# Two layers of a feed-forward network: VectorE rounds the layer-two gate, ScalarE empties the first bank

**Profile.** The page is one execution under the profiler, slowest core; times in us unless marked ns, Lnnn a source line. Parts: engine busy times, 40 slices in busy tenths (PEclk is TensorE's granted clock), DMA queues, the critical chain, the costliest instruction groups (busy, mean ns, idle before and its releaser), DMA issues.

```text
span 1017.3 us, 22411 instructions
## 1 busy us (share of the span) xinstructions
PE 1011.2 (99%) x9256; PEld 934.8 (92%) x9256; DVE 799.6 (79%) x931; ACT 805.1 (79%) x932; POOL 188.9 (19%) x139
## 2 busy tenths in 40 slices
PE   9999999999999999999999999999999999999998
PEld 8999999999999999888888888888889999988887
DVE  7978777787989867878798876787788987586766
ACT  8887778888877768888978777878797776788785
POOL 0020014333200002443310000334330000033331
PEclk9999999999999999999999999999999999999999
DMA  6521000001000000000100000000101000000000
GB/s 166 141 57 25 1 1 1 17 17 32 17 17 17 18 1 1 15 4 17 32 17 16 17 17 2 1 17 10 25 16 33 2 1 2 1 2 16 17 6 27
DMA packets 23829, 21.47 MB, mean 21 GB/s; under 512 B 6704, under 2 KB 18608, under 8 KB 23728
## 3 DMA queue, kind: packets, MB, share of 16 engines
q1 hardware_dynamic: 23424, 19.64, 7.4%
q10 hardware_dynamic: 304, 0.40, 0.1%
HBM read 13.74 MB, written 6.29 MB: 20 GB/s over the span
## 4 chain that ended last, share of the span: by engine, by line
PE 95%; DVE 2%; ACT 2%; issue 1%; ACTq 0%; DVEq 0%
PE ring L960 48%; PE hid L927 47%; DVE stgi L735 0%; ACT g L558 0%; DVE tail L781 0%; ACT ghi L536 0%; DVE mixb L628 0%; DVE tail L772 0%; ACT g L517 0%; DVE glo L722 0%; ACT wi L424 0%; ACT L519 0%; ACT L509 0%; DVE xs L652 0%; DVE wo L678 0%
## 5 line engine op out<-in xcount | busy, mean ns | idle before, releaser
L927 PE MATMUL hid<-xs,wi 64*128 64x512 f32 x4335 | 861.8, 376 | 1.0 <-DVE xs L652 0.3
L960 PE MATMUL ring<-ghi,wo 64*128 64x512 f32 x3054 | 760.2, 376 | 0.3 <-ACT g L558 0.3
L927 PEld LDWEIGHTS hid<-xs,wi 64*128 64x128 f32 x4335 | 693.7, 186 | 37.4 <-DVE stgi L735 1.5
L960 PEld LDWEIGHTS ring<-ghi,wo 64*128 64x128 f32 x3054 | 485.6, 186 | 24.6 <-ACT g L558 0.7
L960 PE MATMUL ring<-glo,wo 64*128 64x512 f32 (+1 forms) x1092 | 396.9, 376 | 0.0
L722 DVE TENSOR_TENSOR glo<-g,ghi 128x1024 fp32r<-128x1024 f32 x215 | 263.2, 1224 | 66.6 <-ACT ghi L536 66.1
L408 POOL TENSOR_TENSOR gsum<-glo 128x512 fp32r<-128x512 f32 x124 | 179.5, 1448 | 686.5 <-DVE glo L722 686.5
L960 PEld LDWEIGHTS ring<-glo,wo 64*128 64x128 f32 (+1 forms) x1092 | 203.1, 186 | 8.3
L558 ACT ACTIVATE g<-hid 128x1024 f32<-128x1024 f32 x127 | 129.7, 1021 | 69.5 <-PE hid L927 67.7
L960 PE MATMUL ring<-gsum,wo 64*128 64x512 f32 x472 | 177.5, 376 | 0.0
L536 ACT ACTIVATE ghi<-g 128x1024 fp32r<-128x1024 f32 x128 | 134.7, 1053 | 43.6 <-PE ring L960 42.9
(11 more groups left out here) (75 smaller groups left out, 549.8 us busy)
## 6 DMA issues: line engine op xcount, KB each, us to landing
outT<-main SPq DMA_DIRECT2D x16, 256.0 KB, 2.0
xa<-x_rows SPq DMA_DIRECT2D x15, 259.0 KB, 3.0
stgo<-w_out SPq DMA_DIRECT2D x16, 128.0 KB, 2.4
outT<-tail SPq DMA_DIRECT2D x16, 128.0 KB, 2.3
xb<-x_rows SPq DMA_DIRECT2D x30, 65.5 KB, 2.9
stgi<-w_in SPq DMA_DIRECT2D x13, 128.0 KB, 2.7
stgi<-w_in SPq DMA_DIRECT2D x26, 64.0 KB, 2.6
stgo<-w_out SPq DMA_DIRECT2D x16, 64.0 KB, 2.6
```

The source lines that it names most:

```text
L927: return eng.matmul(hidden_part(u, t), wt, in_turn(mv), start=start, stop=stop)
L960: return eng.matmul(to, wo[layer(s)][rows, j, k:k + P], in_turn(tile[rows, v % NG, t * TOK:(t + 1) * TOK]), start=rows != LOW and j == 0 a ...
```

**Timings so far.**

- median of 3 runs: 1020.14 us (1019.44 to 1020.21)
- the profiled execution: 1019.18 us, span 1017.3 us
- busy: PE / DVE / ACT / POOL: 1011.2 / 799.6 / 805.1 / 188.9 us
- stretch 140 to 250 us (layer two): PE / DVE / ACT / POOL busy: 109.82 / 86.74 / 92.17 / 39.83 of 110 us
- stretch 268 to 376 us (layer one): PE / DVE / ACT busy: 108.00 / 88.87 / 79.96 of 108 us
- weight loads waiting for the ELU (L735), whole span: 1.5 us in 3 waits, longest 0.5 us
- DVE TENSOR_SCALAR with 128x512 f32 in SBUF, in place (L741): 418 ns
- granted TensorE clock: 0.999

**Task.**

```python
out = np.einsum('hk,bskhg->bshg', w, x_unf)          # w = softmax(weight) over 7 taps
x = out.reshape(B * S, D)
h = x @ w_in_1;  x = (h / (1 + np.exp(-h))) @ w_out_1
h = x @ w_in_2
g = np.where(h > 0.0, h, np.exp(np.minimum(h, 0.0)) - 1.0)
return g @ w_out_2
```

**Modification.** In layer two, VectorE now makes `ghi` with a `tensor_copy` and then `glo`, both right behind the ELU of the same unit. ScalarE's rounding there is gone, except for the last unit. `emptier` gives 0 (ScalarE) for every stage but the last, where before VectorE emptied the first bank if the next stage was of layer two: 16 boundaries of stages change hands. VectorE's `take_tail`, which holds the sum into `tail`, comes behind the ELU of its period instead of ahead of it.

```diff
         def emptier(s):
-            return 1 if s == NSTAGE - 1 else layer(s + 1)
+            return 1 if s == NSTAGE - 1 else 0
...
         # ScalarE
-            def gate_hi(u):
-                eng.wait_ge(s_elu, urank(u))
-                if u >= NG:
-                    eng.wait_ge(s_mm2, u - NG + 1)
-                eng.activation(ghi[:, u % NG, :], gate(u), ACT.Copy).then_inc(s_ghi2, 1)
...
-                elif 0 < u < NUNIT and layer((u - 1) // NPAIR) and not after_next(u):
-                    gate_hi(u - 1)
...
                     empty(u)
-                    if after_next(u):
-                        gate_hi(u - 1)
...
         # VectorE
+            def gate_hi(u):
+                eng.wait_ge(s_elu, urank(u))
+                if u >= NG:
+                    eng.wait_ge(s_mm2, u - NG + 1)
+                eng.tensor_copy(ghi[:, u % NG, :], gate(u)).then_inc(s_ghi2, 1)
...
-                elif 0 < u < NUNIT and layer((u - 1) // NPAIR) and not after_next(u):
-                    gate_low(u - 1)
-                if u < NUNIT:
-                    take_tail(u)
                 if u == NUNIT - 1:
                     end_elu()
                 elif u < NUNIT and layer(u // NPAIR):
                     elu(u)
-                    if after_next(u):
-                        gate_low(u - 1)
+                if u < NUNIT:
+                    take_tail(u)
+                if u < NUNIT - 1 and layer(u // NPAIR):
+                    gate_hi(u)
+                    gate_low(u)
```

More of the change, by code:

```diff
@@ L189, in last_in_gate @@
             return u - NG if layer(u // NPAIR) and (urank(u) - 1) % (GROUP * NPAIR) >= 2 else u - 2
-        def after_next(u):
-            return 0 < u < NUNIT - 1 and layer(u // NPAIR) == 1 and layer((u - 1) // NPAIR) == 1
         def gate_part(t):
```

**Outcome.** The kernel now needs 1.4% more time.

The changed kernel takes 1034.09 us (median, 1033.76 to 1034.42), against 1020.09 us (1019.44 to 1020.21) for the kernel before in the same runs: 14.0 us more, ratio 1.0138 with a 95% interval of 1.0126 to 1.0150. The forecast was 1027 us, in a range of 1022 to 1032.

A forecast was written before the change was run, and what follows sets the result against it. The prediction took TensorE, 99% busy, to bound the kernel: boundary stalls of 5.4 + 3.4 = 8.8 us, less most of 1.5 us of ELU waits, net +7, so 1027 us, range 1022 to 1032.

The forecast's parts named there:

- TensorE bounds the kernel: Whole kernel: TensorE is busy 99% of the span; other engines matter only where it has to wait for them.
- each boundary stalls because ScalarE copies only behind its Exp: Sixteen boundaries into layer two: Exp ends at 178.20, two copies near 179.43, against 179.09 needed; 8.8 us in all.
- The size per boundary: Boundary stalls: 0.45 us at each of twelve within layer two, about 0.85 at each of four from layer one.
- The wait for the second copy: Old first bank at a boundary: both copies out near 179.43, TensorE due at 179.09, a stall of about 0.4 us.
- the third bank: Old second bank at a boundary, needing ScalarE's copy and VectorE's tail sum: adds about 0.05 us.
- the earlier ELU: VectorE's ELU, now first at boundaries: takes back most of the 1.5 us that weight loads waited for it.
- periods to spare: Gate's rounding and low part, now on VectorE: ready periods before TensorE reads them, with no term in the sum.
- VectorE's load: VectorE in layer two: from 87 to about 101 us in 110 if the rounding copy takes 0.7 us.

**Why the kernel became slower, and where the prediction fell short.**

The kernel went from 1020.09 to 1034.09 us. The main cause is the emptying of finished PSUM banks at the sixteen stage boundaries that lead into layer two. There ScalarE must first do the period's Relu and Exp, then two copies out of the first bank; the second ended at 180.53 us in a boundary where TensorE was due to start in that bank at 180.21. TensorE lost 0.67 us at each of the twelve boundaries within layer two and 1.03 us at each of the four from layer one, 12.2 us in all against 1.6 before. That the cause is the second copy behind the Exp is shown twice: with ScalarE rounding as before and both copies on it, the kernel took 1031.89 us, and 1019.86 with one of the two copies given back to VectorE and nothing else changed; in a kernel that kept the rounding on VectorE (the filtered chunk's low parts and the tail sum moved ahead), the same step took it from 1029.99 to 1021.93 us. The other 4.1 us came from the rounding on VectorE, at six places away from the boundaries.

The forecast added 8.8 us at the boundaries and took off 1.5, some 7 in all; the lost time grew by 12.2 less 1.6 at the boundaries and by 4.1 elsewhere, 14.7 in all.

Point by point:

- That TensorE bounds the kernel and that only what it waits for counts: right. Its lost time, added up from the starts of its matmuls, rose by 14.7 us, and the time by 14.0.
- That each boundary stalls because ScalarE copies only behind its Exp: right in mechanism. With this part of the change alone the kernel took 1031.89 us.
- The size per boundary, "0.45 us" for the twelve and 0.85 for the four: too small by 0.2 us each. The wait for the second copy was forecast well (0.4 us, measured 0.38). Two things were missing. TensorE does not come back at full pace: the pair of matmuls behind the wait started 0.32 us later, where 0.215 is usual. And the third bank, which the tail sum behind the ELU holds, cost 0.16 us and not 0.05; with the tail sum put back ahead of the ELU this went, and 0.17 us were lost to a late ELU in its place. With the copies put on VectorE behind its ELU, so that they end about 1.5 us later still, the pair came 1.85 us late, as computed, and the loss was 2.1. This term was 8.8 us and measured 12.2, or 10.6 above the kernel before.
- That the earlier ELU "takes back most of the 1.5 us" that weight loads waited for it: right. In the changed kernel all that the four boundaries from layer one lose is lost in the banks, and nothing to the ELU; with the tail sum ahead of the ELU again, 2.5 us were lost to it there. It is the 1.6 us taken off in the sum above.
- That the rounding on VectorE has "periods to spare", and so was put at nothing: this is the step that failed, by 4.1 us, beside the 3.4 us by which the boundaries were sized too small. It looked only at when TensorE reads the gate, and at VectorE's load, which was forecast rightly (101 us busy in 110, the rounding 0.7 us). It did not ask what stands behind the rounding on VectorE. With the rounding moved alone, and VectorE emptying the banks as before, the kernel took 1035.87 us: the rounding and low part then end 1.46 us into the next period, copies that used to start at 0.74 us start behind them, and the ELU comes last; of 0.74 us lost at a boundary, 0.54 were lost waiting for that ELU. In the changed kernel the ELU has no copies ahead of it, and this cost does not arise. But at six places, three of each of two kinds, the fuller program leaves no room for a stretched operation: the low part of the filtered chunk, 0.75 us elsewhere, took 1.77 us beside GpSimd's sum and made the next ELU late by enough that TensorE lost 0.55 us; the other kind (1.61 us in place of 0.48) cost 0.81. Together 4.1 us. Moving those two operations ahead of the rounding gave 1029.64 us, and holding GpSimd's sum back until they were done, with nothing else changed, 1030.11 us.

The stretched operation was there to be seen in the kernel before, with a mean of 971 ns over sixteen where most took 750; it cost nothing then. The Trainium skill says, in "SBUF — State Buffer", section "Who interferes with whom", that a VectorE instruction with two SBUF inputs contends with a GpSimd instruction that reads SBUF, that the contention is an exclusive lock, and that the order of issue decides who is blocked. The first kind agrees: GpSimd's sum started at 222.81 and ended at 224.26, the VectorE operation that started at 223.04 ended at 224.81, 0.55 us behind it; and an ELU with one SBUF input took 1.21 us with or without the sum. The second kind agrees less well: there VectorE's operation is recorded 0.05 us ahead of the sum and was the one held up all the same, ending 0.28 us behind it. The records show starts, and not the order of issue.

Moving the tail sum behind the ELU, the third part of the change, has no net cost that could be found: put ahead again, on top of the moved low parts, it left the time at 1029.99 against 1029.64 us, as the ELU was then late in its place.

What stays open: why TensorE needs about 0.1 us more for the pair after a wait was not taken apart. The 0.4 to 1.8 us that kernels with ScalarE both copying and rounding lose near the last unit of layer two go with the same stretched operation (1.61 us in place of 0.48) in front of an ELU, but holding GpSimd back was not tried in those kernels.

**What to carry to other kernels.**

When an engine is 99% busy, list for every buffer that it takes over again the time at which it needs it and what ends last ahead of that, on every engine that frees it; here TensorE had 0.2 us to spare for the ELU and 0.9 for the copies, and a second 0.6 us copy or a 0.7 us rounding put in front was paid sixteen times. Work moved to an engine with time left on average should stand behind what others wait for: with two operations of the filtered chunk ahead of the rounding in place of behind it, 4 us came back. Short, urgent work can be split over two engines: that gave back 8 and 12 us here. Count lost time by the starts of the bounding engine's instructions; its busy share stayed at 99%, and the waits listed for its matmuls, about 8 us, showed only half of what was lost.

**What the hardware showed that was not expected.**

- Whether two engines collide went by an operation's operands: VectorE's 128x512 operation with two SBUF inputs took 1.77 us beside a GpSimd addition of 1.45 us, and 0.74 us without it; a 64x256 one took 1.61 us in place of 0.48. An operation with one SBUF input ran beside the same addition at its usual 1.21 us.
- A wait of TensorE costs more than its length: the pair behind it starts 0.29 to 0.32 us later where 0.215 us is usual, in the changed kernel and in the one that came 1.85 us late alike, and behind waits for the ELU too.
- With the copies on VectorE behind its ELU, TensorE's granted clock fell to 0.50 for a few microseconds at three of the boundaries, right behind the wait. This cost about 5 of that run's 42 us.
- VectorE's rounding of 128x1024 f32 to fp32r took 696 ns, where its subtraction over as many columns took 1227 ns and ScalarE's rounding 1049 ns. The Trainium skill lists fp32 `tensor_copy` from SBUF at 2x ("VectorE: DVE Perf Modes", section "The perf-mode tier table"); the trace agrees, and it holds for fp32r as the output.
